# Channel MLP of a fused attention kernel: weight sums moved to GpSimd, their low parts to VectorE, second pair direct, relu in place

**Profiler page.** How to read it: one execution, slowest core, us unless ns; L and a number is a source line. 1 busy time by engine, 2 the same in 40 slices (tenths; PEclk the granted TensorE clock), 3 DMA queues, 4 the chain that set the end, 5 groups by cost and what they waited for, 6 DMA issues and landing times. The chain is left out here.

```text
span 708.9 us, 12170 instructions
## 1 busy us (share of the span) xinstructions
PE 663.0 (94%) x4148; PEld 540.8 (76%) x4148; DVE 526.3 (74%) x1111; ACT 407.0 (57%) x842; POOL 332.3 (47%) x246
## 2 busy tenths in 40 slices
PE   6999999999999979999798999789999999999987
PEld 4676777677766578888687888678888978888866
DVE  6788778887887597777786777786765677786482
ACT  5877777777776654334433343533333666676574
POOL 6453535354440256786557875556762012232020
PEclk9999999999999998999999999999999999999999
DMA  4241223112205860000000000000000000000102
GB/s 149 64 142 61 64 69 105 60 64 75 100 17 164 250 168 1 0 1 1 1 0 1 1 1 1 0 1 1 2 0 1 31 1 1 1 1 31 60 0 90
DMA packets 26940, 31.58 MB, mean 45 GB/s; under 512 B 9664, under 2 KB 20880, under 8 KB 26896
## 3 DMA queue, kind: packets, MB, share of 16 engines
q1 hardware_dynamic: 26896, 31.01, 14.1%
HBM read 26.75 MB, written 3.15 MB: 42 GB/s over the span
## 5 line engine op out<-in xcount | busy, mean ns | idle before, releaser
L441 ACT ACTIVATE probs<-psS,scale_bias 128x768 f32<-128x768 f32 x96 | 95.2, 991 | 31.7 <-DVE scale_bias L529 31.6
L1085 DVE SCALAR_TENSOR_TENSOR hid_l<-c_full,hid_h 128x512 fp32r<-128x512 f32 x46 | 73.5, 1598 | 51.8 <-ACT hid_h L991 51.8
L519 DVE TENSOR_REDUCE negmax<-psS 128x1 f32<-128x768 f32 x96 | 91.6, 954 | 11.4 <-PE psS L339 9.2
L1206 POOL TENSOR_TENSOR w_l<-w_raw,w_h 128x512 fp32r<-128x512 f32 x47 | 74.6, 1588 | 33.3 <-ACT w_h L976 33.3
L919 PE MATMUL psS<-hid_h,w_h 128*128 128x512 f32 x192 | 77.2, 402 | 11.2 <-POOL w_l L1206 11.2
L1198 POOL TENSOR_TENSOR w_l<-s_full,w_h 128x1024 fp32r<-128x1024 f32 x23 | 55.3, 2404 | 64.1 <-ACT w_h L966 64.1
L352 PEld LDWEIGHTS psT<-ident,probs 128*128 128x128 f32 x576 | 65.7, 140 | 23.3 <-issue 17.9
L352 PE MATMUL psT<-ident,probs 128*128 128x128 f32 x576 | 80.9, 276 | 2.2 <-ACT w_raw L450 1.2
L966 ACT ACTIVATE w_h<-s_full 128x1024 fp32r<-128x1024 f32 x23 | 24.4, 1061 | 100.5 <-DVE s_full L1053 100.5
L919 PE MATMUL psS<-hid_l,w_h 128*128 128x512 f32 x192 | 76.4, 398 | 0.0
L919 PE MATMUL psS<-hid_h,w_l 128*128 128x512 f32 x192 | 76.3, 398 | 0.0
(11 more groups left out here) (256 smaller groups left out, 1947.8 us busy)
## 6 DMA issues: line engine op xcount, KB each, us to landing
raw<-qk SPq DMA_DIRECT2D x15, 768.0 KB, 4.6
w_raw<-w SPq DMA_DIRECT2D x16, 256.0 KB, 5.7
w_raw<-w SPq DMA_DIRECT2D x4, 1024.0 KB, 8.0
raw_v<-v_n SPq DMA_DIRECT2D x16, 192.0 KB, 2.4
out<-wqk_raw SPq DMA_DIRECT2D x11, 256.0 KB, 2.0
raw<-qk SPq DMA_DIRECT2D x2, 384.0 KB, 3.4
q_hb<-bits SPq DMA_DIRECT2D x30, 18.0 KB
k_lb<-bits SPq DMA_DIRECT2D x30, 18.0 KB
```

What stands on the lines that cost most here:

```text
L441: nc.scalar.activation(probs[j % 3][:].rearrange("p (c n) -> p c n", c=2), psS[:, j % 2, :, 0:HALF], ACT.Exp, bias=scale_bias[:, p, j, 1:2 ...
L519: nc.vector.tensor_reduce(negmax[:, p, j:j + 1], psS[:, j % 2, :, 0:HALF], AXIS.XY, ALU.max, negate=True).then_inc(rowmax_ready, 1)
L1085: nc.vector.scalar_tensor_tensor(out=hid_l[f][:], in0=c_full[:] if g else direct_banks[f][:, 0:TOK], scalar=0.0, in1=hid_h[f][:].bitcast(F ...
L1206: nc.gpsimd.tensor_tensor(w2_l[tile % 2][:].rearrange("p a b -> p (a b)"), w2_raw[:, tile % FT, :], w2_h[tile % 2][:].rearrange("p a b -> ...
```

**Old kernel.**

| | before |
|---|---|
| time, median of 3 runs | 710.92 us |
| time of the profiled execution | 710.69 us |
| its span in the profile | 708.9 us |
| mean granted TensorE clock | 0.986 |
| busy over the span: TensorE matmul, VectorE, ScalarE, GpSimd | 663.0, 526.3, 407.0, 332.3 us |
| the same from 252 to 552 us, which holds the MLP | 274.75, 222.39, 119.60, 192.78 us |
| first matmul of the direct pair starts at | 253.98 us |
| first and last second-layer matmul start at | 272.1 and 547.1 us |

**Task.**

```python
def _moe_ref(x, U, V, w_ch1, w_ch2):
    xt = x.transpose(0, 2, 1)
    h = xt @ U @ V
    u = x + h.transpose(0, 2, 1)
    ch = np.maximum(u @ w_ch1, 0.0) @ w_ch2
    return (u + ch).astype(np.float32)
```

**Patch.**

- The four weight sums of a pair (`add_s`) are formed by GpSimd, and their low parts (`low_s`) by VectorE; it was the other way round. `add_s(g+1)` now stands at the head of GpSimd's list for a pair.
- Pair 1 is computed directly as pair 0 was; its seven products and weight sums are gone, and A21 of its weights is rounded and split instead.
- `c_full` is two buffers, one for each hidden tile. ScalarE first writes `hid_h`, then runs the relu a second time, in place on `c_full`, and VectorE's low part is a plain subtraction instead of `max` and `subtract` in one.
- TensorE's order is the same in every pair now: first(g), then second(g-1); at the end of a block second(g) follows at once. ScalarE, VectorE and GpSimd have new orders to match, and the 1040-wide weights of the next layer are split near the end of the MLP and not at its start.
- The joined tokens `u_full[0]` are formed by GpSimd inside the MLP, in changed buffers.

```diff
@@ tensor_program
-        direct(0)
-        pe.wait_ge(u_split, NBLK * DT)
-        direct(1)
-        for g in range(LASTG + 1):
-            begins, ends = g % PAIRS == 0 and g > 0, g % PAIRS == PAIRS - 1
-            if begins:
-                begin_first(g)
-                rest_of_first(g)
-            if not ends:
-                begin_first(g + 1)
-            if begins:
-                second(g, 0)
-            if not ends:
-                rest_of_first(g + 1)
-            if not begins:
-                second(g, 0)
-            second(g, 1)
+        direct(0, 0, whole).then_inc(direct_done, 1)
+        pe.wait_ge(u_split, NBLK * DT)
+        direct(0, 1, whole).then_inc(first_done, 1)
+        pe.wait_ge(a_split, 1)
+        direct(1, 0, right)
+        direct(1, 1, right).then_inc(right_half_done, 1)
+        direct(1, 0, left).then_inc(direct_done, 1)
+        direct(1, 1, left).then_inc(first_done, 1)
+        for f in range(2):
+            second(0, f)
+        for g in range(DIRECT, LASTG + 1):
+            first(g)
+            if g % PAIRS > 0:
+                for f in range(2):
+                    second(g - 1, f)
+            if g % PAIRS == PAIRS - 1:
+                for f in range(2):
+                    second(g, f)
@@ scalar_program, relu
-            nc.scalar.activation(hid_h[f][:], c_full[:] if g else direct_banks[f][:, 0:TOK], ACT.Relu).then_inc(relu_done, 1)
+            act.wait_ge((c12_done, c2_done)[f], nth(g))
+            nc.scalar.activation(hid_h[f][:], c_full[f][:], ACT.Relu).then_inc(high_done, 1)
+            act.wait_ge(high_done, 2 * nth(g - 1) + f + 1)
+            nc.scalar.activation(c_full[f][:], c_full[f][:], ACT.Relu).then_inc(relu_done, 1)
@@ scalar_program, loop
+        for g in range(DIRECT + 1, LASTG + 2):
...
+            relu(g - 1, 0)
+            round_second(2 * g - 2)
+            if begins:
+                round_t(n, T4)
+            round_a(g + 1)
+            relu(g - 1, 1)
+            round_second(2 * g - 1)
+            round_s(g + 1)
+            if g <= LASTG:
+                copy_one(g)
...
@@ vector_program
+        def low_s(g):
...
+            dve.wait_ge(s_rounded, nth(g))
+            nc.vector.tensor_tensor(low, s_full[s][:].rearrange("p a d n -> p (a d n)"),
+                                    w_h[s][:, S1:S4 + 1, :, :].rearrange("p a d n -> p (a d n)").bitcast(F32),
+                                    ALU.subtract).then_inc(s_split, 1)
...
         def second_row(g):
...
-            dve.wait_ge(hidden_done, 2 * g + 1)
...
+            if g > DIRECT:
+                dve.wait_ge(hidden_done, 2 * g)
+            nc.vector.tensor_tensor(c_full[1][:, right], banks[1][:, right], u2[:], ALU.add)
+            nc.vector.tensor_tensor(c_full[1][:, left], banks[3][:, right], u2[:], ALU.add).then_inc(c2_done, 1)
...
         def low_hidden(g, f):
...
+                last = nc.vector.tensor_tensor(hid_l[f][:], c_full[f][:], hid_h[f][:].bitcast(F32), ALU.subtract)
...
+        for g in range(DIRECT + 1, LASTG + 2):
...
+            low_hidden(g - 1, 0)
+            if begins:
+                add_t(n, T4)
+            low_hidden(g - 1, 1)
+            if begins:
+                for of in (T2, T3, T4):
+                    low_t(n, of)
+            low_s(g + 1)
             if k == 0:
+                add_y(n - 1)
+            if g <= LASTG:
+                add_u2(g)
+                first_row(g)
+                second_row(g)
...
@@ gpsimd_program
+        def add_s(g):
...
+            if g >= 2:
+                pool.wait_ge(first_done, g - 1)
...
+            nc.gpsimd.tensor_tensor(to[S1], a21, a22, ALU.add).then_inc(s_added, 1)
+            nc.gpsimd.tensor_tensor(to[S3], a11, a21, ALU.subtract).then_inc(s_added, 1)
+            pool.wait_ge(s_added, at + 1)
+            nc.gpsimd.tensor_tensor(to[S2], to[S1], a11, ALU.subtract).then_inc(s_added, 1)
+            pool.wait_ge(s_added, at + 3)
+            nc.gpsimd.tensor_tensor(to[S4], a12, to[S2], ALU.subtract).then_inc(s_added, 1)
...
+        for g in range(DIRECT, LASTG + 2):
             n, k = g // PAIRS, g % PAIRS
+            add_s(g + 1)
+            low_second(2 * g - 2)
             low_second(2 * g - 1)
             low_a(g + 1)
-            low_s(g + 1)
-            low_second(2 * g)
-            if n + 1 < MLP_BLKS and 1 <= k <= DT:
-                join(n + 1, k - 1)
+            if n + 1 < MLP_BLKS and 2 <= k < 2 + DT:
+                join(n + 1, k - 2)
@@ buffers
-            homes["c_full"] = after("c_full", [P, TOK], F32)
+            homes["c_full"] = [after(f"c_full{f}", [P, TOK], F32) for f in range(2)]
```

More of the change, by code:

```diff
@@ L832, in channel_mlp, with nth, direct_bank @@
     wvg_split = sem("wvg_split")
+    def nth(g):
+        return g - DIRECT + 1
+    def direct_bank(g, f):
+        return banks[2 * g + f]
     def tokens(n, half):
@@ L868, in product, with direct, first @@
             return last
[L870 to L882, removed]
+        def direct(g, f, at):
+            for dt in range(DT):
+                a = ((A11, A12), (A21, A22))[f][dt // 2]
+                for m, (w, u) in enumerate(((w_h, x_h), (w_h, x_l), (w_l, x_h))):
+                    last = nc.tensor.matmul(direct_bank(g, f)[:, at], w[g][:, a, dt % 2, :], u[:, dt, at],
+                                            start=(dt == 0 and m == 0), stop=(dt == DT - 1 and m == 2))
+            return last
+        def first(g):
+            n = g // PAIRS
             pe.wait_ge(a_split, g)
-            if g >= 2:
-                pe.wait_ge(u2_done, g - 1)
+            if g > DIRECT:
+                pe.wait_ge(u2_done, nth(g - 1))
             product(banks[0][:, left], g, A11, "B11")
-            pe.wait_ge(s_split, g)
-            pe.wait_ge(t_split, 3 * (g // PAIRS) + 1)
+            pe.wait_ge(s_split, nth(g))
+            pe.wait_ge(t_split, 3 * n + 1)
             product(banks[0][:, right], g, S2, T2).then_inc(six_ready, 1)
[L892 to L895, removed]
+            if g > DIRECT:
+                pe.wait_ge(c2_done, nth(g - 1))
             product(banks[1][:, left], g, A12, "B21")
@@ L1007, in scalar_program @@
         round_a(1)
-        round_s(1)
+        relu(0, 0)
+        round_second(1)
+        relu(0, 1)
+        round_a(2)
+        round_s(2)
         for of in (T2, T3, T4):
             round_t(0, of)
-        relu(0, 0)
+        relu(1, 0)
+        round_second(2)
         round_t(0, T1)
[L1013 to L1016, removed]
-            n, k = g // PAIRS, g % PAIRS
+        round_a(3)
@@ L1018, in scalar_program @@
+        relu(1, 1)
+        round_second(3)
+        round_s(3)
+        copy_one(2)
+        for g in range(DIRECT + 1, LASTG + 2):
+            n, k = g // PAIRS, g % PAIRS
+            begins = k == 0 and g <= LASTG
+            if begins:
+                round_t(n, T2)
+                round_t(n, T3)
+            relu(g - 1, 0)
[4 more added lines that the diff above has]
+            relu(g - 1, 1)
             round_second(2 * g - 1)
-            if k == 0:
-                for of in (T2, T3, T4):
-                    round_t(n, of)
@@ L1037, in vector_program @@
     def vector_program(dve):
-        def add_s(g):
+        def low_s(g):
             if g > LASTG:
                 return
[L1041 to L1053, removed]
+            s = g % 2
+            low = w_l[s][:, S1:S4 + 1, :, :].rearrange("p a d n -> p (a d n)")
+            dve.wait_ge(s_rounded, nth(g))
+            nc.vector.tensor_tensor(low, s_full[s][:].rearrange("p a d n -> p (a d n)"),
+                                    w_h[s][:, S1:S4 + 1, :, :].rearrange("p a d n -> p (a d n)").bitcast(F32),
+                                    ALU.subtract).then_inc(s_split, 1)
@@ L1055, in add_u2 @@
         def add_u2(g):
-            dve.wait_ge(one_copied, g)
-            if g >= 2:
-                dve.wait_ge(c2_done, g - 1)
+            dve.wait_ge(one_copied, nth(g))
+            if g > DIRECT:
+                dve.wait_ge(c2_done, nth(g - 1))
             nc.vector.tensor_tensor(u2[:], banks[0][:, right], one[:], ALU.add).then_inc(u2_done, 1)
         def first_row(g):
-            dve.wait_ge(five_ready, g)
-            if g >= 2:
-                dve.wait_ge(hidden_done, 2 * g)
-            nc.vector.tensor_tensor(c_full[:, left], banks[1][:, left], one[:], ALU.add)
@@ L1066, in first_row @@
[L1066 to L1075, removed]
@@ L1077, in second_row @@
-        def second_row(g):
-            dve.wait_ge(u3_done, g)
-            dve.wait_ge(hidden_done, 2 * g + 1)
-            nc.vector.tensor_tensor(c_full[:, right], banks[1][:, right], u2[:], ALU.add)
-            nc.vector.tensor_tensor(c_full[:, left], banks[3][:, right], u2[:], ALU.add).then_inc(c2_done, 1)
+            dve.wait_ge(five_ready, nth(g))
+            if g > DIRECT:
+                dve.wait_ge(hidden_done, 2 * g - 1)
+            nc.vector.tensor_tensor(c_full[0][:, left], banks[1][:, left], one[:], ALU.add)
```

(124 more changed lines are left out.)

60 lines of the change are left out of this document (27 added, 33 removed).

**After the run.** Change in run time: -2.9%.

The changed kernel takes 690.63 us (median of 4 runs, 689.56 to 690.86) against 711.19 us before: ratio 0.971, 95% interval 0.9693 to 0.9727. It is faster by 20.6 us.

A forecast was written before the change was run, and what follows sets the result against it. TensorE should bound the MLP: 252.5 us of work plus 18 us of kept losses gives 270.5 us for the stage, 23 us less than now, so 688 us for the kernel, between 679 and 700.

The forecast's parts named there:

- TensorE bounds the stage and about 41 us of it were lost: MLP stage: TensorE's 24 pairs need about 252 us of 293.5; some 41 us go to waits and a lowered clock.
- The wait for `c_full` goes, through a second buffer: MLP pairs: TensorE waits in nearly every pair for the one `c_full`; a second buffer removes that wait.
- VectorE's 1598 ns pass over the hidden tile gets shorter: MLP pairs, VectorE: the change shortens its 1598 ns pass over the hidden tile; no new length given.
- ScalarE has room for two more passes: MLP pairs, ScalarE: it gains two passes a pair and has room for them.
- GpSimd comes close to TensorE, 9.8 of 10.5 us: MLP pairs: GpSimd's work rises to some 9.8 us a pair with the joins, against TensorE's 10.5 us.
- The strongest way to the other side: MLP: GpSimd and VectorE disturb each other, GpSimd takes 12.3 us a pair and bounds; kernel 713 us; slower given 0.04.
- The exchange as a plain price of 1.0 us on GpSimd: MLP pairs: GpSimd gives up a 2404 ns pass for four of about 858 ns, 1.0 us more a pair.
- The losses kept: MLP stage: loss still expected after the change, 8 us over pairs, 7 at boundaries and end, 3 at start; 18 together.
- The boundary term: MLP block boundaries and the end: 7 us of loss kept there in the forecast.

**Why the prediction was right, and where its terms were off.**

**The main cause.** The kernel gained 20.6 us, of which 9.8 us came from the steady pairs (those inside a block of 8) that fell from 11.44 us (10.97 us in the last block) to 10.45 us, TensorE's own pace, and in block 2 to at most 10.8 us. They had been held by two chains of about equal length: weight sums, formed only after the pair's last product, then their rounding and their low part, which the next first layer needs; and the relu behind that rounding, the low part of the hidden tile, and the second row of the single `c_full`. The change cuts the first chain by forming the sums a pair earlier. It cuts the second by new lists, in which the relu no longer stands behind that rounding, and by a second buffer. In the kernel before, the second buffer with the second row ahead of the sums made it 7.5 us slower, the earlier sums alone 7.0 us faster, both together 11.6 us faster, with all pairs of the last block at 10.45 us. Another 7.6 us came at the block changes; the earlier sums alone brought 4.3 us there. The last 3.8 us came at the start, where pairs 0 and 1, both direct, take 11.3 us instead of 18.1 and the first layer of pair 2 takes 8.3 instead of 5.3; that the direct pair is the reason is read from the traces, and no run took it back by itself.

**TensorE bounds the stage and about 41 us of it were lost.** Right: the stage took 293.4 us, its work is 252 us, and the changed kernel has a stretch of 27.54 us with TensorE busy for all of it. One reading was off: at the start of the stage TensorE waited 4.0 us for the low part of the token sums, and not for second-layer weights.

**The wait for `c_full` goes, through a second buffer.** The wait went, but the buffer was not what took it away. The changed kernel with one buffer runs nearly all its steady pairs at 10.45 us and loses 5.1 us, most of it in the first pairs of a block; the kernel before with two buffers stays at 11.43 us. The prediction read TensorE's last wait and stopped there. It counted 8.0 us for `c_full`, and overlooked that the wait for the low part of the sums came 1.4 us earlier in the same pair, so that removing one leaves the other.

**VectorE's 1598 ns pass over the hidden tile gets shorter, and ScalarE has room for two more passes.** Wrong in both. The mean did fall to 1000 ns, but not because the pass became lighter: with the one pass put back and the second relu left out its mean was 907 ns, and the changed kernel took 686.17 us, 4.5 us less. The pass takes 0.69 us in either form when no GpSimd pass is under way as it begins; 1598 ns was a mean over passes that waited. In the kernel before 16 of the 46 took 0.68 to 0.69 us, and the other 30 began during a GpSimd pass and ended 0.55 us after it. One began at 310.23 us while GpSimd worked from 309.75 to 312.15 us, and ended at 312.70 us. The Trainium skill, page "SBUF — State Buffer", section "SBUF: two separate sides", calls the ports that the two engines share an exclusive lock, held for the whole instruction; by that rule the pass waits until 312.15 us and then runs, and the trace agrees, with 0.55 us left after that moment. ScalarE had room on the mean, but at the end of a block the rounding of second-layer weights stands behind the relu, and there each extra 0.63 us is on TensorE's path.

**GpSimd comes close to TensorE, 9.8 of 10.5 us.** Right, and closer than said: it was busy for 26.75 of 27.54 us in block 1, where TensorE was not held, and for 10.71 of 10.79 us in a pair of block 2, where it was the bound by a little (0.9 us over the block). The strongest way to the other side, GpSimd stretched by a quarter to 12.3 us a pair, did not come: four sums took 3.67 us a pair on the mean instead of the 3.43 us assumed. Its mechanism was at work, though: a sum takes 0.73 us alone, so the assumed 0.86 us already held waiting for VectorE, and GpSimd's 128x512 low part of the first-layer weights went from 1385 to 1914 ns on the mean (1.29 us alone).

**The exchange as a plain price of 1.0 us on GpSimd.** It was worth more than it cost: with the sums back on VectorE the changed kernel took 696.02 us, 5.4 us more. That kernel loses 6.7 us at the start and in the third pair of blocks 2 and 3, and gets a little back in the other pairs of block 2, where GpSimd no longer holds TensorE.

**The losses kept: 8 us in the pairs, 7 us at boundaries and end, 3 us at the start.** Measured: about 1 us in the steady pairs, about 16 us at the boundaries and the end (14.8 us of it in the last two second layers of the blocks, which take 17.46, 18.59 and 11.87 us, against 11.05 us of work each), 3.4 us at the start. So 18 us were kept and 20.3 us measured: one term was 7 us too high and another 9 us too low, and that 688 us lay only 2.6 us from 690.63 us is luck. The boundary term failed because 7 us leave no room for the stall at the end of blocks 1 and 2 and the slow clock behind it, and the change did not take them away: TensorE stood for 4.29 us in each before, and for 3.70 and 4.87 us after. ScalarE waits 6.8 us there for the token sums of the next block with the relu queued behind, while it is busy for only 63% of the span. After the stall TensorE's granted clock is 0.50 (1.2 GHz) from 341 to 346 us, where 12 matmuls take 5.0 us instead of 2.8. The stall of block 1 before:

```profile
349.68 0.79 PE L919 MATMUL psS<-hid_h,w_h 128*128 128x512 f32 x1 [4.29 <-POOL w_l L1206]
```

The order on ScalarE is only a part of the cause: with the first tile's relu ahead of the rounding of two token sums the stage became 1.4 us shorter, without the second relu 4.0 us.

**What to carry to other kernels.**

When an engine waits shortly for one thing in every turn of a pipeline, look how much earlier its other inputs came: if another came only just before, freeing one chain shows little, or a loss if the other is pushed back. Move work that depends on nothing recent (here sums of weights) to the head of the list for a turn before moving it to another engine. Look whether the engine that takes work over has any idle time left in every block, and not only in the one looked at. An engine's mean load says nothing of a block's edge; there, read what stands ahead of the needed instruction in its own list, and take the mean of a pass for its cost only after looking at its shortest.

**What the runs showed of the hardware.**

- VectorE and GpSimd did not work side by side on passes that read two tensors in SBUF. VectorE's 128x512 low part of the hidden tile takes 0.69 us alone; in the kernel before all 30 that began during a GpSimd pass ended 0.55 us after it, and in the changed kernel so did every one that had over 0.2 us of that pass to wait for. It takes 2.47 us when it starts behind a 2.40 us pass of GpSimd; GpSimd's 128x512 pass takes 1.29 us alone and 2.28 us when VectorE's 1.49 us pass began 0.35 us ahead of it. VectorE's 128x256 additions with one input in PSUM take 0.41 us beside that GpSimd pass.
- `max` and `subtract` in one VectorE pass and a plain subtraction, both from SBUF in fp32 at 128x512, take the same 0.69 us.
- TensorE's granted clock fell to 0.50 (1.2 GHz) in the course of a stall of 3.70 us (337.16 to 340.86 us) and stayed there until 346 us; the stretch of 17.46 us around it has 0.80 on the mean. Without the second relu pass the stall is 2.36 us and the stretch has 0.89. The two short waits in each pair of the kernel before (0.2 and 0.6 us) left it at 1.00.
